# Preparing one expert of a mixture beside the last group of dense pieces, and ordering all experts by the tokens of five groups

**Trace summary.** One profiled execution on the slowest core, in us unless ns is written; L12 is line 12 of the kernel. 1 busy time (PEld: TensorE's weight loads), 2 busy tenths in 40 slices (PEclk: granted clock), 3 DMA queues, 4 the chain that ended last, 5 costly groups with the idle time before them and its releaser, 6 DMA issues.

```text
span 884.1 us, 29661 instructions
## 1 busy us (share of the span) xinstructions
PE 818.0 (93%) x11977; PEld 670.7 (76%) x11978; DVE 488.7 (55%) x882; ACT 341.0 (39%) x630; POOL 321.3 (36%) x373
## 2 busy tenths in 40 slices
PE   4899989999999999999999999954799999999995
PEld 1555657787779777977887798843699899899894
DVE  2778777757775787578667514343653333333331
ACT  1544545545653654464555413204432222121220
POOL 6455544444444445445442008602022221221221
PEclk9999989999999999999999999976799999999998
DMA  8544412111131112122201101029211111111111
GB/s 264 154 126 115 104 29 53 42 42 41 42 90 44 42 44 78 41 46 58 70 19 35 56 14 45 1 70 356 76 47 37 45 43 37 42 36 45 45 37 31
DMA packets 55387, 58.37 MB, mean 66 GB/s; under 512 B 28392, under 2 KB 47608, under 8 KB 54368
## 3 DMA queue, kind: packets, MB, share of 16 engines
q1 hardware_dynamic: 51744, 46.16, 17.9%
q0 software_dynamic: 3520, 10.44, 3.9%
HBM read 42.41 MB, written 9.84 MB: 59 GB/s over the span
## 4 chain that ended last, share of the span: by engine, by line
PE 80%; DVE 8%; POOL 4%; issue 3%; ACT 2%; DMA 1%; SPq 0%; DVEq 0%; POOLq 0%; ACTq 0%
PE banks L1531 22%; PE banks L1680 13%; PE banks L1694 12%; PE banks L1549 10%; PE banks L1494 3%; PE banks L1711 2%; PE banks L1334 2%; PE banks L1380 2%; DVE xr L1014 2%; PE banks L1474 2%; PE banks L1452 2%; POOL nm L580 1%; POOL inv L584 1%; PE banks L1462 1%; PE banks L1441 1%
## 5 line engine op out<-in xcount | busy, mean ns | idle before, releaser
L1531 PE MATMUL banks<-xr,w12r 128*128 128x512 f32 x864 | 223.5, 405 | 1.3 <-DVE xr L1014 1.3
L1531 PEld LDWEIGHTS banks<-xr,w12r 128*128 128x128 f32 x864 | 156.4, 189 | 38.1 <-DVE xr L1014 3.6
L1680 PE MATMUL banks<-experts,kept 128*128 x486 | 124.6, 411 | 8.9 <-DVE experts L1265 8.1
L1680 PEld LDWEIGHTS banks<-experts,kept 128*128 128x128 f32 x486 | 92.8, 196 | 30.2 <-issue 9.6
L1694 PE MATMUL banks<-experts,kept 128*128 x624 | 115.0, 340 | 0.0
L1549 PE MATMUL banks<-kept,hr 128*128 128x392 f32 x576 | 112.1, 346 | 0.0
L1694 PEld LDWEIGHTS banks<-experts,kept 128*128 128x128 f32 x624 | 107.3, 188 | 0.0
L1549 PEld LDWEIGHTS banks<-kept,hr 128*128 128x128 f32 x576 | 100.7, 188 | 2.0
L699 ACT ACTIVATE inv<-banks 128x512 f16<-128x512 f32 x96 | 57.2, 595 | 88.6 <-PE banks L1347 46.3
L568 POOL TENSOR_TENSOR kb<-keys,beta_sb 128x384 f32<-128x384 f32 x24 | 22.7, 945 | 181.1 <-PE banks L1484 181.1
L940 DVE TENSOR_TENSOR picked<-inv,masks_sb 128x512 f16<-128x512 f16 x96 | 50.8, 530 | 58.9 <-ACT inv L699 58.2
(11 more groups left out here) (163 smaller groups left out, 1263.3 us busy)
## 6 DMA issues: line engine op xcount, KB each, us to landing
raw<-in_moe_w SPq DMA_DIRECT2D x6, 1536.0 KB, 7.6
kq<-in_qT SPq DMA_DIRECT2D x24, 256.0 KB, 2.7
vals<-in_v SPq DMA_DIRECT2D x25, 192.0 KB, 2.8
kept_rows<-rows SPq DMA_DIRECT2D x6, 770.0 KB, 4.8
kraw<-in_k SPq DMA_DIRECT2D x24, 192.0 KB, 2.5
w3T<-in_w3T SPq DMA_DIRECT2D x8, 512.0 KB, 4.4
w<-in_w SPq DMA_DIRECT2D x8, 384.0 KB, 3.7
xT<-yT SPq DMA_DIRECT2D x96, 32.0 KB, 1.9
```

The source lines that it names most:

```text
L1531: last = mm(psum[:, UP + w, :], w12r[:, p, w, k, j * P:(j + 1) * P], xr[:, r, k, :], start=(k == 0 and p == r), stop=(k == KT - 1 and p == 1))
L1680: last = mm(psum[:, f, :], xsr[:, w, p, k, :], experts[:, bass.ds(slot * (2 * WE) + at, FF // 2)], start=(k == 0 and p == r), stop=(k == K ...
```

**Timings so far.**

| | before |
|---|---|
| time, median of 3 runs | 884.7 us (884.5 to 885.63) |
| the profiled execution | 885.81 us, span 884.1 us |
| PE busy | 818.0 us (93%) |
| DVE / ACT / POOL busy | 488.7 / 341.0 / 321.3 us |
| mean granted TensorE clock | 0.973 |
| chain that ended last | PE 80%, DVE 8%, POOL 4%, issue 3% |

**Reference program.**

```python
x = attention(q, k, v, beta)                  # (3072, 384)
x = ((x @ w1) * (x @ w2)) @ w3 @ w_out        # dense block, d_ff 1024
logits = x @ w_gate + modality_bias[modality_id]
e_idx = argmax(logits, axis=1)
gate_w = probs[arange(N), e_idx]              # softmax of the logits
for e in range(8):
    mask = e_idx == e
    h = maximum(x[mask] @ w1[e], 0.0)
    out[mask] = gate_w[mask, None] * (h @ w2[e])
```

**Change tried.**

- The counts of the first five groups choose a "lead" expert, the one with most tokens (`lead`, at piece 10 of the last group). Its weights are loaded at once and split by ScalarE and VectorE beside the down-pieces (17 to 21) of the last group.
- All experts are taken in the order of their tokens of five groups rather than in the order of their number.
- The token lists of the first five groups are placed at piece 16 (`place_tokens(range(LISTED))`) and turned into an index there; the first two tiles, which belong to the lead expert whatever the last group brings, are gathered from it and transposed at piece 23. The lists of the last group are added to the same PSUM bank afterwards and the index is computed again.
- After the last dense piece TensorE starts with the up-product of tile 0. The ranks of the last group come between its halves, the placing of the last lists between the halves of tile 1. The table is awaited ahead of tile 2 and no longer ahead of tile 0.
- The buffers are laid out anew so that the expert's split weights lie over `w12r`, `hr`, `xr`, `asb`, and its raw weights over buffers of the attention. The last group's rows in DRAM are filled once with other rows ahead of time, and their real store waits for the two early gathers.

```diff
+LEAD, LIST, PLACED, TURNED = 10, 11, 16, 23
+LEAD_UPPER = {17: (("w1", 0),), 18: (("w1", 1),), 20: (("w2", 0),)}
+LEAD_LOWER = {18: (("w1", 0),), 19: (("w1", 1),), 21: (("w2", 0),)}
+EARLY = 2
+POOLED = 4
...
 # sync engine
+            sp.wait_ge(q["lead_ready"], 1)
+            leads = sp.value_load(early[0:1, 0:1], min_val=0, max_val=E - 1)
+            for at, size, name in ((0, KT * FF, "w1"), (KT * FF, FT * DM, "w2")):
+                sp.dma_start(raw[:, at:at + size], a[f"moe2_{name}"][bass.ds(leads, 1)].rearrange("o p n -> p (o n)")
+                             ).then_inc(q[f"expert_{name}_in"], 16)
             keep_rows(C - 1)
             sp.wait_ge(q["ranks_ready"], 1)
-            for k in range(E):
+            sp.wait_ge(q["slots_begun"], 1)
+            for k in range(1, E):
...
-                        if k == 1 and name == "w1":
-                            for w in range(2):
-                                sp.wait_ge(x_in[w], 16)
...
 # GpSimd
-            pool.wait_ge(q["table_ready"], 1)
+            pool.wait_ge(q["index_begun"], 1)
+            pool.wait_ge(q["rows_kept"], 16 * (C - 1))
+            pool.wait_ge(q["rows_filled"], 16)
+            for n in range(EARLY):
+                gather(n, n)
             pool.wait_ge(q["index_ready"], 1)
             pool.wait_ge(q["rows_kept"], 16 * C)
-            for n in range(AHEAD):
-                gather(n, n)
+            gather(EARLY, EARLY)
+            pool.wait_ge(q["table_ready"], 1)
...
 # ScalarE, in dense()
+                    if c == C - 1 and k == TURNED:
+                        for n in range(EARLY):
+                            take_tokens(n, n)
                     if k in ROWS:
                         take_row(c, ROWS.index(k))
+                    if c == C - 1:
+                        for name, half in LEAD_UPPER.get(k, ()):
+                            act.wait_ge(q["up_b"], FT * C)
+                            split(0, name, [half])
...
 # VectorE, in dense()
+                        if k == LEAD:
+                            lead()
+                        if k == LIST:
+                            dve.wait_ge(q["place_ready"], C - 1)
+                            dve.wait_ge(q["slots_in"], 16)
+                            list_units(range(POOLED * B, LISTED), "last_listed")
+                        if k == PLACED:
+                            dve.wait_ge(q["slots_begun"], 1)
+                            number_slots("index_begun")
+                        for name, half in LEAD_LOWER.get(k, ()):
+                            split(0, name, [half])
+                        if k == TURNED:
+                            for n in range(EARLY):
+                                take_tokens(n, n)
...
 # VectorE, after the dense pieces: the counts by expert, then
+            lower_hid(0)
+            dve.wait_ge(q["slots_found"], 1)
+            dve.wait_ge(q["index_taken"], EARLY)
+            number_slots("index_ready")
+            take_hid(1)
+            # then the table of tiles, table_ready
...
 # TensorE, in dense()
+                    if c == C - 1 and k == PLACED:
+                        place_tokens(range(LISTED)).then_inc(q["slots_begun"], 1)
+                    if c == C - 1 and k == TURNED:
+                        for n in range(EARLY):
+                            x_transposes(n, n, 0)
...
-            place_tokens(range(UNITS - B))
-            ranks(C - 1)
-            mm(psum[:, 7, 0:E], planes16[:, W_ONE], seen[:, (C - 1) % 2], start=True, stop=False)
-            for t in range(B):
-                last = mm(psum[:, 7, 0:E], planes16[:, W_ONE], hot[:, t], start=False, stop=(t == B - 1))
-            last.then_inc(q["count_done"], 1)
-            place_tokens(range(UNITS - B, UNITS)).then_inc(q["slots_found"], 1)
-            pe.wait_ge(q["table_ready"], 1)
...
 # TensorE, in up_expert()
+                    if is_early(n, 1):
+                        pe.wait_ge(q["rows_ready"], B * C - 1 + f)
+                        if f:
+                            ranks(C - 1)
+                    if is_early(n, EARLY) and n and f:
+                        place_tokens(range(LISTED, UNITS)).then_inc(q["slots_found"], 1)
...
-            x_transposes(0, 0, 0)
-            x_transposes(1, 1, 0)
             up_expert(0, 0, *expert_of(0))
             def tile(i, r):
                 n = i * TURN + r
+                if isinstance(n, int) and n == EARLY:
+                    pe.wait_ge(q["table_ready"], 1)
...
+                if is_early(n, EARLY):
+                    if n == 0:
+                        up_expert(1, 1, *coming)
+                    down_expert(n, r % 2, *this)
+                    if n:
+                        x_transposes(2, 2, 0)
+                        up_expert(2, 0, *coming)
+                        x_transposes(3, 3, 0)
+                    return
```

More of the change, by code:

```diff
@@ L195, in program @@
         late = ExitStack()
[L196 to L212, removed]
         slots = sbuf(late, "slots_sb", [P, NO_SLOT])
         late_at = sbuf(late, "late_at", [P, NO_SLOT])
+        found = sbuf(late, "found", [P, NO_SLOT])
         index = sbuf(late, "index", [P, NO_SLOT + 1, 2], U32)
@@ L217, in program @@
         numbers = sbuf(late, "numbers", [P, M_END - M_STARTS])
+        table = sbuf(late, "table", [P, 4, TABLE + 1], I32)
+        ttab = sbuf(late, "ttab", [P, 4, TABLE])
+        ntile = sbuf(late, "ntile", [P, 7, E])
+        ahead = sbuf(late, "ahead", [P, 2, E, E])
+        last_rank = sbuf(late, "last_rank", [P, 1])
+        ends = sbuf(late, "ends", [P, 2])
+        lead_is = sbuf(late, "lead_is", [P, 2, E])
+        lead_red = sbuf(late, "lead_red", [P, 3])
+        early = sbuf(late, "early", [P, 2 + EARLY], I32)
+        spare = sbuf(late, "spare", [P, SPARE])
+        experts = sbuf(late, "experts", [P, SLOTS * 2 * WE], F32R)
+        raw = sbuf(late, "raw", [P, SLOTS * WE])
+        xs = sbuf(late, "xs", [P, TURN, ROW])
+        ys = sbuf(late, "ys", [P, TURN, DM])
+        xsr = sbuf(late, "xsr", [P, 2, 2, KT, P], F32R)
+        last_lane_is = sbuf(late, "last_lane_is", [P, B, P], F16)
+        last_column_is = sbuf(late, "last_column_is", [P, B, NO_SLOT], F16)
+        sooner = sbuf(late, "sooner", [P, E, E])
         late.close()
-        xsr = kept[:, 0:4 * KT * P].rearrange("p (w r k t) -> p w r k t", w=2, r=2, k=KT)
-        hTr = kept[:, 4 * KT * P:4 * KT * P + 2 * FT * P].rearrange("p (r k t) -> p r k t", r=2, k=FT)
+        listed = raw[:, WE:WE + LISTED * (P + NO_SLOT) // 2].bitcast(F16)
+        lane_is = listed[:, 0:LISTED * P].rearrange("p (t l) -> p t l", t=LISTED)
+        column_is = listed[:, LISTED * P:].rearrange("p (t l) -> p t l", t=LISTED)
         ident = planes[:, :]
@@ L265, in back_of, with ranks_of, total_of, lists_of @@
             return psum[:, BACK + g // HH, at:at + R]
+        def ranks_of(c):
+            at = LAST_RANKS if c == C - 1 else RANKS
+            return psum[:, BACK, at:at + B * E].rearrange("p (t e) -> p t e", t=B)
+        def total_of(c):
+            at = (LAST_RANKS if c == C - 1 else RANKS) + B * E
+            return psum[:, BACK, at:at + E]
+        def lists_of(t):
+            return (lane_is[:, t, :], column_is[:, t, :]) if t < LISTED else \
+                (last_lane_is[:, t - LISTED, :], last_column_is[:, t - LISTED, :])
         def by_side(ap):
@@ L391, in next_expert, with is_early @@
         def next_expert(eng, n):
-            return [eng.value_load(table[0:1, 3, bass.ds(n + ahead, 1)], min_val=0, max_val=E - 1)
-                    for ahead in (1, 0)]
+            return [eng.value_load(table[0:1, 3, bass.ds(at, 1)], min_val=0, max_val=E - 1)
+                    for at in (n + 1, 0 if isinstance(n, int) and n == EARLY else n)]
+        def is_early(n, tiles):
+            return isinstance(n, int) and n < tiles
         def split_next(eng, n, rank, before, split, name):
             with eng.If(rank > before):
-                if not isinstance(n, int) or n > 0:
-                    eng.wait_ge(q["tile_done"], n)
+                eng.wait_ge(q["tile_done"], n)
                 split(rank, name)
@@ L629, in _ @@
             pool.wait_ge(q["slots_in"], 16)
-            for c in range(C - 1):
+            for c in range(POOLED):
                 pool.wait_ge(q["place_ready"], c + 1)
@@ L637, in gather @@
             def gather(n, r):
-                at = pool.value_load(table[0:1, 0, bass.ds(n, 1)], min_val=0, max_val=NO_SLOT)
+                known = is_early(n, EARLY + 1)
+                at = pool.value_load(early[0:1, 1 + n:2 + n] if known else table[0:1, 0, bass.ds(n, 1)],
+                                     min_val=0, max_val=NO_SLOT)
                 nc.gpsimd.tensor_copy(index_now[:, r, :], index[:, bass.ds(at, 1), :].rearrange("p o k -> p (o k)")
@@ L783, in take_gate_rows, with split, each, take_tokens @@
                                      ).then_inc(q["wgo_rows"], 1)
+            def split(rank, name, halves_of=(0, 1)):
```

(147 more changed lines are left out.)

120 lines of the change are left out of this document (57 added, 63 removed).

**After the run.** The changed kernel takes 858.75 us (median of 4 runs, 857.16 to 859.48) against 885.16 us before (4 runs, 884.5 to 887.51). The two medians lie 26.4 us apart. 855 us was forecast, with 850 to 861 us as range. The profiled execution took 859.48 us, with a span of 857.6 us.

A forecast was written before the change was run, and what follows sets the result against it. TensorE was taken to bound the kernel nearly everywhere, except at the seam. The seam's 61.8 us becomes 31.3 us including dense-stage stretch, 30.5 less; 884.7 - 30.5 plus half a microsecond gives 855 us, range 850 to 861.

The forecast's parts named there:

- The feared case: Last group: in-order ScalarE and VectorE queues hold row evacuations, TensorE idles at half clock; 887 us, chance of slower 0.02.
- The seam up to tile 3 after the dense end: Dense end to tile 3's up-product: 61.8 us before; after, 24.3 us of work plus about 4.5 us of waits.
- What the dense stage gains in length: Dense stage: placing (1.58 us), early transposes and counts stretch it by about 2.5 us.
- From tile 3 on both kernels do the same: Tile 3 to the end: no difference between the kernels, so the 30.5 us saved comes straight off 884.7.
- The loads and the third gather: Beside the last group: loads land in about 7.6 us each, given some 14 us; the third gather lands just ahead of use.
- gather 2: Behind the dense end: lands about 20 us after it, just ahead of its use, though expert 1 loads beside it.
- The adding up: Whole kernel: 884.7 - 30.5 given as about 854.5 us, plus half a microsecond, predicted as 855 us.
- the half microsecond for small stalls: Last group: half a microsecond added to the sum for small stalls.
- one serial chain of lists, gather and splits: Seam before the change: lists, tile table, index, gather of 6.04 us, then splits of a freshly loaded expert, all serial.

**Why the prediction was right, and where it was off.**

The main cause of the 26.4 us is that the seam between the dense block and the experts no longer stops TensorE. From the end of the last dense piece to the up-product of tile 3 it took 61.8 us before and 30.0 us after. In the kernel before, TensorE waited there 3.3 us for the last group's lists, 14.1 us for the first gather and 8.1 us for the split of a second expert's weights, and ran the products behind those waits at a lowered clock. In the changed kernel the longest wait after 570 us is 1.5 us. This is shown in parts:

- **The order of the experts is a third of it.** With the order alone changed in the kernel before, the time fell by 9.3 us, to 876.8 us (ratio 0.9891), and of its waits only the 8.1 us for the second expert's weights vanished. Expert 0 has one tile, so taking it first asks for the next expert's load and split within one tile. The reverse test agrees: the changed kernel with that expert put between the two large ones (13 and 12 tiles) took 866.78 us, 8 us more, with a wait of 5.5 us at just that place.
- **The preparation beside the dense pieces is the other two thirds, and it is a joint effect.** With only the weights held back until the dense end the changed kernel took 874.99 us; with only the first tokens gathered behind the full index it took 883.23 us. Weights (load, upper part, lower part) and tokens (lists, index, gather, transposes) are two chains side by side. The kernel before shows the tie in its timeline, shown below the list: VectorE was done with the lower part of the first half of `w1` at 604.12 us (602.36 + 1.76), and the first gather let TensorE go at 604.26 us. Shortening one leaves the other as the end: with the weights early and the tokens late the first up-product began 23.8 us behind the dense end, and with neither early, in the same order of experts, 23.5 us. That the kernel with early weights and late tokens is even slower than the one with neither has causes besides: its gathers ran beside the next expert's load (7.40 us for the second), the added placing of 1.67 us stood in the dense stage, and its tiles from tile 3 on took 1.2 us longer in all.
- **The work moved under the dense pieces was free for TensorE.** It was busy for all 19.50 us of that stretch, with VectorE busy for 10.60 us and ScalarE for 8.31 us. The feared case, that their in-order queues would hold the row evacuations behind a late load and push the time to 887 us, did not come. The load was issued at 559.5 us, the first split began at 569.47 us, and the early rows were transposed at 584.8 us, 10 us behind the issue of their first gather.

The tie in the timeline of the kernel before (start, us, what; the last bracket has the idle time before it and what ended it):

```profile
602.36 1.76 DVE L1265 TENSOR_TENSOR experts<-raw,experts  x1 [6.53 <-ACT experts L863]
...
604.26 1.51 PE L1660 MATMUL banks<-planes_sb,xs 128*128 128x128 f32 x6 [14.12 <-DMA xs<-kept_rows,index_now]
```

The forecast was 855 us; 858.75 us were measured. In the profiled executions the span fell by 26.5 us: the seam up to tile 3 is 31.8 us shorter, the dense stage ends 4.2 us later (587.6 instead of 583.4 us), and the stretch from tile 3 to the end is 1.1 us longer (240.0 instead of 238.9 us). The steps of the sum:

- *The seam up to tile 3 after the dense end*: 28.8 us were forecast (24.3 of products and transposes, 4.5 of waits), 30.0 were measured. The waits came to 4.0 us. The products were sized at their steady 4.17 and 4.20 us, but a product that follows even a short wait took 4.44 to 4.47 us, and the transposes of `hid` 1.07 instead of 0.87 us. That accounts for most of the 1.2 us.
- *What the dense stage gains in length*: 2.5 us forecast; 1.67 (placing), 0.66 (early transposes) and 0.1 us (counts) measured, 2.4 us.
- *The end of the last group's up-pieces*: the other 1.7 us by which the dense stage ends later are there ahead of the placing, as the up-pieces end at 568.11 us instead of 566.43. This point scatters between executions of kernels that are alike up to there: 567.70 us against 566.43 in the old form, and 568.11, 567.97, 567.46 and 566.49 us in the new one. So it is likely chance of the two executions, and not a cost of the change; no run settles it.
- *"From tile 3 on both kernels do the same"*: not quite. Their tiles take 9.62 us instead of 9.57, as the down-product takes 4.22 to 4.23 us instead of 4.17 to 4.19. Over 23 tiles that is 1.1 us. All four profiled kernels with the new layout of the buffers show the longer one, and the order alone in the old layout shows the shorter. The layout is the suspect; no run isolated it.
- *The loads and the third gather*: the prediction gave the loads of the first expert some 14 us ahead of the splits. 10.0 us lay between their issue and the first split, and that was enough. It had gather 2 land about 20 us behind the dense end, just ahead of its use: issued at 600.33 us, it landed 7.2 us later, 19.9 us behind the dense end and 2 us ahead of its transposes.
- *The adding up*: 884.7 less 30.5 is 854.2 and not 854.5; with the half microsecond for small stalls it rounds to 855 all the same. 1.2, 1.7 and 1.1 us, less that half, are 3.5 of the 3.75 us between 855 and 858.75.
- *What the prediction did not name*: it put the whole hole down to one serial chain of lists, gather and splits. Weights and tokens were two chains side by side, and a third of the gain was the order. It carried the sum to tile 3, behind the wait of 8.1 us, and so counted the gain of the order without knowing it for one. The number was right; the reading of the cause was incomplete by a third, and that this did not show in the number is luck of where the sum was ended.

The clock comes on top of each wait. In the kernel before the first two up-products took 6.77 and 6.87 us instead of 4.20, 5.2 us of the gain. Ahead of the first, TensorE's granted clock had fallen to 0.50, its lower level of 1.2 GHz (590 to 600 us, 0.13 us busy); it had been at 1.00, 2.4 GHz, up to the dense end. Ahead of the second it stood idle again, and the granted clock was 0.51 from 618.4 to 623.4 us. In the changed kernel it stays at 1.00. The Trainium skill ("TensorE: Matmul & The Clock Gate", Part 1: The HAM clock gate) says that the throttled state is the default and that activity releases it; the traces agree, with 0.50 in the idle 590 to 600 us of the kernel before and 1.00 again from 630 us on.

**What to carry to other kernels.**

Where two stages meet through a data-dependent table, list every chain that ends at the first product of the new stage and measure where each ends; if two end within a microsecond of each other, only moving both pays. Order data-dependent work so that the first unit is large enough to hide the preparation of the second; a small unit is best put last, where nothing has to be prepared behind it. Price a wait of TensorE as the wait and the slow products behind it: 5.5 us of idleness cost 7.8 us here.

**What the runs showed of the hardware.**

- A wait of 5.5 us was enough to lower the granted clock: the next up-product took 6.50 us instead of 4.20, at a granted clock of 0.65 over its window. In the changed kernel the 30 us behind the dense end held waits of 0.5 to 1.5 us, and the granted clock over them was 1.00.
- An indirect gather of 128 rows landed in 3.1 us in the median of the whole changed kernel. Beside a running load of expert weights they took longer: 6.04 us in the kernel before, with the DMA engines busy for 0.94 of that stretch, and 7.40 us with a share of 0.99 in the kernel with the tokens late. The Trainium skill ("DMA: Bandwidth & Descriptors", Issuing engines are not separate DMA queues) says that transfers issued by different engines end up on the same 16 DMA engines and interleave there; the trace agrees, as the gather was issued by GpSimd and the load by SyncE.
- Behind waits of 0.5 to 1.5 us, and at a granted clock of 1.00, a group of products took 4.44 to 4.47 us instead of 4.19 to 4.23.
- Executions with the weights loaded late scattered by 6.5 us (871.19 to 877.68), those of the changed kernel by 2.3 us (857.16 to 859.48). What sets the scatter of the late load was not tried.
